# Turning attention probabilities with VectorE's 32x32 squares instead of TensorE transposes, and a third accumulator for layer 1

**Trace summary.** The page is one execution under the profiler, slowest core; times in us unless marked ns, Lnnn a source line. Parts: engine busy times, 40 slices in busy tenths (PEclk is TensorE's granted clock), DMA queues, the critical chain, the costliest instruction groups (busy, mean ns, idle before and its releaser), DMA issues.

```text
span 743.4 us, 12661 instructions
## 1 busy us (share of the span) xinstructions
PE 736.2 (99%) x4706; PEld 653.0 (88%) x4706; DVE 302.1 (41%) x746; ACT 329.9 (44%) x795; POOL 309.0 (42%) x237
## 2 busy tenths in 40 slices
PE   8999999999999999999999999999999999999998
PEld 6998888888888888999999889989899898999986
DVE  5642242243222024353147522645644453266334
ACT  6854444354520201454255543474554455245332
POOL 4631121111110520565068752676774376267321
PEclk9999999999999999999999999999999999999999
DMA  9842221221002100110011020011210004001302
GB/s 339 299 158 82 99 89 59 63 86 39 21 0 86 57 1 0 57 56 0 0 57 58 0 86 1 1 72 42 79 64 2 1 0 152 19 2 57 114 0 86
DMA packets 24040, 46.18 MB, mean 62 GB/s; under 512 B 2224, under 2 KB 3632, under 8 KB 23984
## 3 DMA queue, kind: packets, MB, share of 16 engines
q1 hardware_dynamic: 23552, 44.97, 17.7%
q10 hardware_dynamic: 432, 0.46, 0.2%
HBM read 37.55 MB, written 7.86 MB: 61 GB/s over the span
## 4 chain that ended last, share of the span: by engine, by line
PE 96%; ACT 2%; DVE 1%; DMA 1%; issue 0%; POOL 0%; ACTq 0%; DVEq 0%
PE wide L566 29%; PE wide L647 26%; PE bank L627 24%; PE wide L600 10%; PE bank L538 2%; PE wide L514 2%; PE bank L523 2%; ACT prob L669 1%; PE wide L551 1%; DMA q<-q_dram 1%; DVE part_in L994 0%; ACT pT L684 0%; DVE prob L878 0%; POOL prob L1053 0%; ACT safe L678 0%
## 5 line engine op out<-in xcount | busy, mean ns | idle before, releaser
L566 PE MATMUL wide<-xT,w 128*128 128x512 f32 (+1 forms) x1032 | 228.4, 377 | 0.0
L566 PEld LDWEIGHTS wide<-xT,w 128*128 128x128 f32 x1032 | 180.5, 188 | 34.3 <-issue 1.7
L647 PE MATMUL wide<-w4s,gT 128*128 128x512 f32 x864 | 205.6, 391 | 0.0
L647 PEld LDWEIGHTS wide<-w4s,gT 128*128 128x128 f32 x864 | 161.4, 188 | 32.1 <-POOL gT L1045 0.5
L1045 POOL TENSOR_TENSOR gT<-g,gT 128x384 fp32r<-128x384 f32 x96 | 111.3, 1169 | 175.4 <-ACT gT L664 175.4
L627 PE MATMUL bank<-yT,w3s 128*128 128x384 f32 x1008 | 183.5, 336 | 0.0
L627 PEld LDWEIGHTS bank<-yT,w3s 128*128 128x128 f32 x1008 | 177.1, 188 | 4.1 <-DVE g L986 0.3
L968 DVE TENSOR_TENSOR pu<-bank,pu 128x384 f32<-128x384 f32 x72 | 40.1, 557 | 174.9 <-PE bank L627 173.0
L1053 POOL TENSOR_TENSOR prob<-prob,row_inv 128x512 f32<-128x512 f32 x36 | 38.1, 1063 | 152.7 <-DVE row_inv L884 152.6
L791 ACT ACTIVATE g_sq<-g_sq,half 128x384 f32<-128x384 f32 x96 | 58.9, 616 | 85.4 <-DVE g_sq L980 83.4
L898 DVE TENSOR_TENSOR h<-wide,h 128x512 f32<-128x512 f32 (+1 forms) x60 | 38.1, 634 | 94.1 <-PE wide L566 93.9
(11 more groups left out here) (56 smaller groups left out, 538.6 us busy)
## 6 DMA issues: line engine op xcount, KB each, us to landing
v<-v_dram SPq DMA_DIRECT2D x36, 256.0 KB, 4.0
raw<-w_dram SPq DMA_DIRECT2D x16, 512.0 KB, 3.6
h<-moe_w_dram SPq DMA_DIRECT2D x12, 384.0 KB, 6.5
k<-k_dram SPq DMA_DIRECT2D x16, 288.0 KB, 5.1
q<-q_dram SPq DMA_DIRECT2D x16, 256.0 KB, 4.5
part_dram<-o_sb SPq DMA_DIRECT2D x12, 256.0 KB, 2.0
part_in<-part_dram SPq DMA_DIRECT2D x2, 1536.0 KB, 6.8
out_dram<-part_in SPq DMA_DIRECT2D x11, 256.0 KB, 2.0
```

Of the source, the lines that this page charges most:

```text
L566: mm = pe.matmul(acc[bank][:, cols], w123[:, wp, w, kc, c * P:(c + 1) * P], xT[:, x_side(t), xp, kc, 0:TOKENS[t]], start=(kc == x == 0), s ...
L647: mm = pe.matmul(acc4[b], gT[:, k, gp, tb * P:(tb + 1) * P], w4s[pair_f(g) % HALF_F][:, wp, f, :], start=(first and x == 0), stop=(last an ...
```

**Starting point.**

| what | value |
|---|---|
| median of 3 runs | 745.41 us (745.23 to 747.02) |
| span of the profiled execution | 743.4 us |
| TensorE matmul (PE) busy | 736.2 us, 99% |
| VectorE (DVE) busy | 302.1 us, 41% |
| ScalarE (ACT) busy | 329.9 us, 44% |
| GpSimd (POOL) busy | 309.0 us, 42% |
| chain that ended last, by engine | PE 96%, ACT 2%, DVE 1%, DMA 1% |
| of the chain: layer 1 (L566), transposes (L523), values (L538), scores (L514) | 29%, 2%, 2%, 2% |
| granted TensorE clock | 1.00 in every stretch asked for from 0 to 743 us |

**Reference program.**

```python
# attention: 4 batches, 8 heads, 576 positions, head size 64, a causal window of 64
scores = where(mask, q @ k.T / 8, -1e9)                 # 0 <= i - j < 64
attn = exp(scores - max); attn /= attn.sum() + 1e-9
x = (attn @ v) as (2304, 512)
# first MLP (F1 = 768), its products are layers 1 and 2
h = maximum(maximum(x @ w1, x @ w2), x @ w3)
y = h @ w_out
# second MLP (F2 = 2048), layers 3 and 4
h = y @ w_in
g = where(h >= 1, h, where(h <= -1, 0, (h + 1)**2 / 4))
out = g @ w_out2                                        # everything float32
```

**Patch.** Of the pairs from the ninth on (tiles 2, 3 and 4, 24 of the 36 steps) the probabilities are no longer transposed by TensorE and copied by ScalarE. VectorE writes `pT` from `prob` in SBUF, in twelve 32x32-square instructions a step, each on 32 partitions and four blocks; squares that the window leaves zero are not written, and keep the zeros of the first 12 steps. The freed PSUM bank becomes a third accumulator of layer 1 from its second tile on. One row of the table of places changes too.

```diff
+BY_DVE = 2 * PAIRS
+BLOCK = 32
+TURNS = 12
...
-SPREAD = {1: (3.1, 0.92), 2: (3.84, 1.35), 3: (3.93, 2.3), 4: (0.41, 2.66)}
+SPREAD = {1: (3.1, 0.92), 2: (3.84, 1.35), 3: (3.93, 2.3), 4: (1.5, 2.0)}
...
-    "DVE": {"max": ("score", -0.2), "invert": ("score", 0.9), "x_lo": ("values", 0.5)},
+    "DVE": {"max": ("score", -0.2), "invert": ("score", 0.9), "turned": ("values", -2.4), "x_lo": ("values", 0.5)},
...
+TURN_APART = 0.7
...
+    if kind == "turned":
+        return spot(n) + TURN_APART * part
...
+def indices(kind):
+
+    if kind == "turned":
+        return range(steps_of(BY_DVE)[0], ALL_STEPS)
+    if kind in ("probs", "p"):
+        return range(PAIRS, steps_of(BY_DVE)[0])
+    return range(PAIRS, ALL_PAIRS if kind in OF_PAIRS else ALL_STEPS)
...
+    acc3 = [*acc, p_in]
...
-        return gr % 2, slice(0, TOKENS[t]), GROUPS * t + gr + 1
+        return gr % (3 if t else 2), slice(0, TOKENS[t]), GROUPS * t + gr + 1
+
+    def freed(bank, t, gr):
+
+        if t == 0:
+            return GROUPS // 2 * t + gr // 2 + ACC_CREDIT
+        nth = GROUPS // 3 * (t - 1) + gr // 3
+        return nth if bank == 2 else ACC_CREDIT + GROUPS // 2 + nth
...
+    def placed_by(n):
+
+        return TURNS * (steps_of(n)[1] - steps_of(BY_DVE)[0])
...
         def values(n):
...
-            pe.wait_ge(p_copied, end)
+            if n < BY_DVE:
+                pe.wait_ge(p_copied, end)
+            else:
+                pe.wait_ge(p_placed, placed_by(n))
...
         def layer1(t, gr):
...
-            pe.wait_ge(acc_free[bank], GROUPS // 2 * t + gr // 2 + ACC_CREDIT)
+            if t == 1 and bank == 2:
+                pe.wait_ge(p_copied, steps_of(BY_DVE)[0])
+            after(pe, acc_free[bank], freed(bank, t, gr))
...
         def maxima(s):
...
-            after(dve, p_turned, s - PROBS + 1)
+            if s - PROBS < steps_of(BY_DVE)[0]:
+                after(dve, p_turned, s - PROBS + 1)
+            else:
+                dve.wait_ge(p_placed, placed_by(PAIR_OF[s - PROBS]))
...
+        def turn(s):
+
+            dve.wait_ge(normed, s + 1)
+            dve.wait_ge(valued, PAIR_OF[s - PROBS] + 1)
+            of = prob[:, s % PROBS, :, :]
+            to = pT[:, s % PROBS, :].rearrange("p (i k) -> p i k", k=SPAN)
+            for i in range(SPAN // BLOCK):
+                rows = slice(i * BLOCK, (i + 1) * BLOCK)
+                for j in range(i % 2, i % 2 + 3):
+                    keys = slice(j * BLOCK, (j + 1) * BLOCK)
+                    dve.transpose(to[keys, :, rows], of[rows, :, keys]).then_inc(p_placed, 1)
```

More of the change, by code:

```diff
@@ L194, in in_order @@
         at = -math.inf
-        for i in range(PAIRS, ALL_PAIRS if kind in OF_PAIRS else ALL_STEPS):
+        for i in indices(kind):
             at = max(at, place(kind, i, near) + around)
@@ L328, in attention_mlp_kernel @@
     p_turned, p_copied, valued = sem("p_turned"), sem("p_copied"), sem("valued")
+    p_placed = sem("p_placed")
     x_hi, x_lo = sem("x_hi"), sem("x_lo")
     l1_done = sem("l1_done")
-    acc_free = [sem("acc_free0"), sem("acc_free1")]
+    acc_free = [sem("acc_free0"), sem("acc_free1"), sem("acc_free2")]
     wo1_hi, wo1_lo = sem("wo1_hi"), sem("wo1_lo")
@@ L366, in acc_of, with all_freed @@
             return gr // 2, slice(gr % 2 * TOKENS[0], (gr % 2 + 1) * TOKENS[0]), gr // 2 * 2 + 2
-        return gr % 2, slice(0, TOKENS[t]), GROUPS * t + gr + 1
+        return gr % (3 if t else 2), slice(0, TOKENS[t]), GROUPS * t + gr + 1
[4 more added lines that the diff above has]
+        return nth if bank == 2 else ACC_CREDIT + GROUPS // 2 + nth
+    def all_freed(bank):
+        return freed(bank, L1_TILES, bank)
     w_dram = [w.rearrange("(k p) n -> p k n", p=P) for w in (w1, w2, w3)]
@@ L565, in layer1 @@
                 for x, (wp, xp) in enumerate(PASSES):
-                    mm = pe.matmul(acc[bank][:, cols], w123[:, wp, w, kc, c * P:(c + 1) * P],
+                    mm = pe.matmul(acc3[bank][:, cols], w123[:, wp, w, kc, c * P:(c + 1) * P],
                                    xT[:, x_side(t), xp, kc, 0:TOKENS[t]],
@@ L594, in _ @@
                 if c < 2:
-                    pe.wait_ge(acc_free[c], GROUPS // 2 * L1_TILES + ACC_CREDIT)
+                    pe.wait_ge(acc_free[c], all_freed(c))
                 if c == 0:
@@ L603, in _ @@
                 mm.then_inc(l2_done, 1)
+        pe.wait_ge(acc_free[2], all_freed(2))
         def product(g, m):
@@ L693, in layer1 @@
             start = TOK * FIRST_PIECE[t]
-            act.activation(h1[:, gr, start:start + TOKENS[t]], acc[bank][:, cols], ACT.Copy).then_inc(acc_free[bank], 1)
+            act.activation(h1[:, gr, start:start + TOKENS[t]], acc3[bank][:, cols], ACT.Copy).then_inc(acc_free[bank], 1)
         def weights_hi(n, kc):
@@ L762, in _ @@
             h1_parts(t)
-        for b in range(2):
-            act.wait_ge(acc_free[b], GROUPS // 2 * L1_TILES + ACC_CREDIT)
+        for b in range(3):
+            act.wait_ge(acc_free[b], all_freed(b))
         for t_at in range(MTILES):
@@ L896, in layer1 @@
             start, cols = TOK * FIRST_PIECE[t], TOKENS[t]
-            h = h1[:, gr % C1, start:start + cols]
-            dve.tensor_tensor(h, acc[gr % 2][:, 0:cols], h, ALU.max).then_inc(acc_free[gr % 2], 1)
+            h, bank = h1[:, gr % C1, start:start + cols], acc_of(t, gr)[0]
+            dve.tensor_tensor(h, acc3[bank][:, 0:cols], h, ALU.max).then_inc(acc_free[bank], 1)
         for b in range(2):
@@ L906, in _ @@
                 invert(i)
+            elif kind == "turned":
+                turn(i)
             elif kind == "x_lo":
```

**Forecast.** The prediction took TensorE, 99% busy, to bound the stretch where the change acts. It summed 745.4 - 10.6 (transposes gone) + 1.7 (stalls in tile 2) = 736.5 us, range 734.0 to 742.5.

**Outcome.** The kernel now needs 0.86% more time.

The kernel after the change took 752.0 us (median of 4 runs, 751.1 to 753.6), the kernel before 746.2 us beside it: ratio 1.0086, 95% interval 1.0070 to 1.0101. It is slower by 5.8 us. The profiled execution has a span of 749.5 us, 6.1 us more than before.

A forecast was written before the change was run, and what follows sets the result against it.

The forecast's parts named there:

- all such stalls: TensorE's stalls in tile 2: some 0.4 us for each of its four pairs, entered as 1.7 us in the sum.
- The saving: Four transposes a step leave TensorE's chain for pairs 8 to 19: 24 steps x 0.44 us = 10.6 us.
- The price of a square: On VectorE, 0.2 us a square, from the masked maximum's spacing: 2.4 us a step, some 58 us in all.
- The forecast's way to slower: Strided, non-overlapping VectorE squares cost 0.6 us; twelve pairs lose 6 us each, about 807 us; slower by over 0.3%: chance 0.08.
- The margin: In tile 2, the second turn and up to two evictions end about 10.6 us after scores; 11.2 us available.
- Tiles 3 and 4 were taken to have room: Tiles 3 and 4 mostly have a lead of two pairs and more room; no stalls counted there.
- The third accumulator: In layer 1, saves nothing by itself, as TensorE does not wait for accumulators; gives VectorE more room to be late.

**Why the prediction was wrong: the squares cost 4.0 us a step, and stood too late for that.**

**Outcome and cause.** The change was forecast to save 9 us (736.5 us) and cost 5.8 (752.0 against 746.2 us, ratio 1.0086, 1.0070 to 1.0101). The cause is that VectorE's twelve squares, the turn of a step, take 4.0 us, and in its list they start so late for that price that TensorE waits for the turned probabilities at nine of twelve pairs, 13.9 us in all. The forecast had 1.7 us for all such stalls (0.4 us at each of tile 2's four pairs, which make 1.6). The waits outweigh the transposes that TensorE no longer does, 10.6 us by the forecast's count. Two runs show it. With three wide turns of 0.70 us a step in their place (which leaves the probabilities misplaced) and nothing else altered, the time was 734.0 us and no such wait was left. With the same squares as in the change, but cut into pieces of three and placed earlier, and the scores of tile 2 two pairs ahead, it was 736.0 us (ratio 0.9866, 0.9847 to 0.9886).

**The saving was right.** 24 steps at 0.44 us were forecast to leave TensorE's path, 10.6 us. TensorE's busy time fell by 9.3 us, and the two kernels without waits for the turn gained 9.6 and 11.8 us. From the values of one pair to those of the next it was 14.19 us before and 13.23 with the wide turns: 0.96 us a pair, 11.5 in all, because the matmuls behind the transposes become a little faster too.

**The price of a square was the first step that failed.** It was read from VectorE's masked maximum over 128 partitions, 128 elements, spaced 0.21 us, and set at 0.2 us: 2.4 us a step. A square takes 0.33 us, spaced, so 4.0 us a step and 8.0 a pair. The row had the right number of elements, but each of its instructions stays on the partitions of the one in front. Squares that do so are spaced 0.21 us as well, whether they cover 32 or 128 partitions. Each square of the change reads or writes other partitions than the one in front, and starts 0.03 us after that one has ended. The forecast's way to slower named this, that a square does not overlap the next; it set the price at 0.6 us, for which no row stood. The Trainium skill, "VectorE: DVE Perf Modes", section "Two Vector instructions with no wait between them", says, as a model, that an instruction which starts in another group of 32 partitions than the last read or write is started only when all earlier ones have finished. The spacings above agree with it. By the Trainium skill, "Vector Engine (DVE) Microarchitecture Reference", section "The reshape front-end and per-opcode configuration", a transpose sustains one element a cycle; 64 elements were worth 0.067 us here, 1.05 ns each. How long a cycle is was not measured here, so that is no test of it.

**The margin was therefore gone.** The prediction worked out, for tile 2, that probabilities are ready 6.8 us after the scores, that the last turn and two evictions end at 10.6 us, and that TensorE wants them at 11.2. It counted one turn only behind the second normalization, as if the first were done by then; but with the first normalized at 4.9 us, a turn of 2.4 ends at 7.3, and the sum comes to 11.1. In the trace the two turns run in one piece, from 77.48 to 85.46 us, after scores that end at 72.69: 12.8 us. The first did not hide behind the second step's normalization: it stands behind that step's reciprocal in VectorE's list, which waited 2.04 us for ScalarE's sum. Still, the price alone decides here. Two turns of 2.4 us from 77.48 would have ended at 82.3, and TensorE was ready for them at 83.8. At that price a pair's turns are 3.2 us shorter, and the longest of the nine waits is 2.4 us. So by this estimate none of them would be left, though no kernel with such a price was run.

**Tiles 3 and 4 were taken to have room, and did not.** Their lead of two pairs makes the probabilities ready early, but the turns were placed 2.4 and 1.7 groups ahead of the values whatever the lead. At 2.7 us a group, with attention's matmuls between, that is some 7 us by estimate, for two turns of 4.0 us and the evictions among them. Six of the nine waits, 8.3 us, are there. The prediction looked at when the input is ready, and not at where the work stands in an in-order list. Tile 2 has the other 5.7 us: with pieces and earlier places everywhere but in tile 2, the kernel took 741.8 us and had 5.4 us of such waits.

**It was not VectorE's capacity.** The forecast's way to slower was an overloaded VectorE: squares of 0.6 us, 807 us in all. The squares did cost more than forecast, but VectorE was busy only 47.5 of 60.2 us in tile 3's stretch of the kernel after, while TensorE waited for it. In the kernel with pieces it was busy 56.0 of 63 us and TensorE did not wait. An engine at 79% can be late when the order is wrong, and on time at 89% when it is right.

**The third accumulator** was rightly said to save nothing by itself (734.2 us with two, 734.0 with three, with the wide turns), and it proved necessary: without it the change took 766.5 us, and the kernel with pieces 748.9 instead of 736.0. The new places for tile 4, which the prediction passed over, are worth 6.6 us in the kernel with pieces: without them it took 742.6 us.

**What stays open.** The profiled execution is 6.1 us longer. 2.7 us of that arise before the ninth pair's probabilities are turned, where the change moves nothing: from longer waits for a load of q and for a split of x, and from a granted clock of 0.69 and 0.50 in the 4 us behind the first. Why that load came later is not shown. The other 3.4 us are 13.9 of waits less the transposes, which leaves 0.1 us by the forecast's 10.6 and 1.0 us by the traces' 11.5; that 1.0 us is not traced in full. The mean granted clock was 0.993 to 0.998 in the four runs after (751.1 to 753.6 us) and 0.999 to 1.000 before; the profile shows where it fell for the first of them alone.

**What to carry to other kernels.**

Work that moves from the busiest engine to an idle one must be priced in its own form (above all, whether the partitions change from one instruction to the next), and then placed: write down when its input is ready, how long it takes, and how far ahead of its user it stands in the engine's list. When such work comes in blocks longer than the slack of the engine's other duties, cut it in pieces and start it as early as its inputs allow. Before giving up a change that moved the time the wrong way, replace the moved work by something nearly free: here that showed 11.8 us to be had, and 9.6 were got with the same instructions, by their order and by the scores' lead in tile 2.

**What the runs showed of the hardware.**

A VectorE transpose of 128 elements a partition is spaced (0.70 - 0.27)/2 = 0.21 us from the next over 128 partitions, and also 0.21 us over 32 partitions, as long as the next one stays on the same partitions. Where the next one reads or writes other partitions, it starts only 0.03 us after this one has ended. That makes 0.29 us between squares in place and 0.33 us between squares that move to other partitions. A quarter of the data took more than half as long again.

After TensorE had been idle for 4.5 us, in the change with two accumulators, its granted clock stood at 0.52 in the next 3 us, that is at 1.2 instead of 2.4 GHz for nearly all of them, and was back at 1.00 after that. In that kernel this happened several times, and its mean granted clock was 0.984 to 0.989, against 0.999 to 1.000 for the kernel before. Length of the wait is not all: in the kernel after, the clock fell to 0.50 behind a wait of 1.9 us near the start, and stayed at 1.00 behind one of 2.4 us at 101 us.
